# Gate and value products as 15 block products of signed sums, with streamed weights

## What was changed

The twelve blocks of hidden units are taken three at a time, and the six groups of tokens two at a time (1024 tokens, a "super"). A unit is now one gate or one value product of a 3 x 3 grid of weight blocks (hidden by contraction) with a 3 x 2 grid of y blocks (contraction by tokens). It was 18 block products; it becomes 15, each of a signed sum of weight blocks with a signed sum of y blocks. There are 3 supers x 8 units = 24 units. One block product is three matmuls of 128x512 as before.

- The results of a unit come out of sums of the 15 products. Some products accumulate on one another in PSUM; ScalarE copies three states of a bank out per unit, and VectorE reads banks 13 times per unit to add and subtract. The 15 products share two PSUM banks, alternating; six banks now collect outputs.
- The signed sums of weights are made by GpSimd in the first super, one unit ahead, split, stored to HBM, and in the other two supers loaded from there.
- The signed sums of y are made by GpSimd: for the first super during steps 15 to 18 of the attention, for the others during the units of the super before, through HBM. ScalarE makes the hi part, GpSimd the lo part.
- Between the products of a unit, TensorE does the 9 output block products (of the pair of units before).
- Where the phases meet, the products of units 0 and 1 alternate with the last parts of the first MLP.

```diff
-            def gate_or_value(which, n, p, f):
-                if which == 0:
-                    at_least(pe, prod_ready, n - 1)
-                ps = (gate_ps, val_ps)[which][f % 2]
-                for k in range(KD):
-                    hi, lo = (weights(t, which, k, f) for t in (gv_hi, gv_lo))
-                    mm = three_pass(ps[:, :], hi, lo, y_hi[p][:, k, :], y_lo[p][:, k, :], k == 0, k == KD - 1)
...
+            READ_BY = {0: 12, 1: 13, 6: 2, 7: 3, 8: 4, 9: 5, 10: 6, 11: 7, 12: 9, 13: 10, 14: 11}
+            def wait_bank(U, step):
+                if step == 2:
+                    pe.wait_ge(snap_kept, 3 * U + 1)
+                elif step == 3:
+                    pe.wait_ge(bank_read, READS * U + 1)
+                elif step in (4, 5):
+                    pe.wait_ge(snap_kept, 3 * U + step - 2)
+                elif step in READ_BY:
+                    at_least(pe, bank_read, READS * (U - (step < 2)) + READ_BY[step])
...
+            def product(U, step):
+                if U or step > 1:
+                    wait_bank(U, step)
+                wait_operands(U, step)
+                w_hi, w_lo = w_op(U, step)
+                three_pass(product_ps[(PRODUCTS * U + step) % 2][:, :], w_hi, w_lo,
+                           y_ops[:, step, 0, :], y_ops[:, step, 1, :], step in FRESH, True,
+                           skip_group_check=True).then_inc(product_done, 1)
...
+        FILLED = (1, 3, 5, 7, 9, 10, 11, 13, 14)
+            def unit(U):
+                for step in range(PRODUCTS):
+                    product(U, step)
+                    if step in FILLED:
+                        block_i = FILLED.index(step)
+                        out_block(U // 2 - 1, 3 * (U % 2) + block_i // KD, block_i % KD)
...
+        # VectorE, a gate unit; a value unit has the same 13 reads with multiply 0 and 1 and prod_lo 0
+            def gate_unit(v):
+                U = 2 * v
+                prod_lo_part(v - 1, 1)
+                multiply(v - 1, 2)
+                read_w(U)
+                prod_lo_part(v - 1, 2)
+                multiply(v - 1, 3)
+                read_01(U)
+                read_10(U)
+                prod_lo_part(v - 1, 3)
+                multiply(v - 1, 4)
+                read_00(U)
+                prod_lo_part(v - 1, 4)
+                read_11(U)
+                result(U, 0)
+                multiply(v - 1, 5)
+                result(U, 1)
+                prod_lo_part(v - 1, 5)
+                read_both(U)
+                for i in range(2, 6):
+                    result(U, i)
...
+        # ScalarE, a gate unit
+                snap_first(U)
+                prod_hi_part(v - 1, 2)
+                snap_second(U)
+                prod_hi_part(v - 1, 3)
+                snap_third(U)
+                if w_here:
+                    w_hi_part(U + 1, 0)
+                prod_hi_part(v - 1, 4)
+                if w_here:
+                    w_hi_part(U + 1, 1)
+                if u == 0:
+                    for p in range(8, 12):
+                        y_hi_part(p, s)
...
+        # GpSimd, after the attention
+            for U in range(ALL_UNITS):
+                s, u = U // UNITS + 1, U % UNITS
+                if U + 1 < UNITS:
+                    add_weights(U + 1)
+                    w_lo_parts(U + 1)
+                if U < UNITS:
+                    for f in range(*WO_IN_UNIT.get(u, (0, 0))):
+                        wo_lo_part(f)
+                if s < SUPERS:
+                    for i in range(*SUMS_IN_UNIT.get(u, (0, 0))):
+                        sum_y(s, i)
+                    if u == UNITS - 1:
+                        for p in range(PRODUCTS):
+                            y_lo_part(p, s)
```

More of the change, by code:

```diff
@@ L269, in loads_of, with y_lo_slot, w_op, w_lo_slot @@
             return per * (n // 2 + 1) if isinstance(n, int) else (n - b % 2) * (per // 2) + per
[L271 to L291, removed]
+        def y_lo_slot(p):
+            return y_plain[:, p, 1, :]
+        def w_op(U, p):
+            i = OP_OF_STEP[p]
+            return w_ops[:, U % 2, i, 0, :], w_ops[:, U % 2, i, 1, :]
+        def w_lo_slot(U, i, n=1):
+            return w_plain[:, U % 2, i:i + n, 1, :]
+        def prod_slot(q, part):
+            i = q % 7
+            return prods_front[:, i, part, :] if i < 4 else prods_back[:, i - 4, part, :]
+        def prod_plain(q, part):
+            i = q % 7
+            return prods_front_plain[:, i, part, :] if i < 4 else prods_back_plain[:, i - 4, part, :]
+        def first_unit(U):
+            return U % UNITS == 0
+        def made_here(U):
+            return 0 <= U < UNITS
+        OP_OF_STEP = (0, 1, 6, 7, 8, 9, 2, 3, 10, 11, 12, 4, 5, 13, 14)
+        FRESH = (0, 1, 4, 5, 10, 11, 12)
+        A20, A22, A01, A11, A02, A10, A00, A12, A21 = range(M3 * KD)
+        RESULTS = ((2, 0), (2, 1), (0, 0), (1, 1), (1, 0), (0, 1))
+        RAW_Y = {2: (0, 0), 3: (2, 1), 8: (1, 0), 9: (1, 1)}
+        SUM_OF_STEP = {14: 0, 4: 1, 6: 2, 13: 3, 5: 4, 7: 5, 0: 6, 1: 7, 10: 8, 11: 9, 12: 10}
+        SUMS_IN_UNIT = {2: (0, 3), 3: (3, 5), 4: (5, 7), 5: (7, 9), 6: (9, 11)}
+        WO_IN_UNIT = {1: (0, 3), 2: (3, 5), 3: (5, 7), 4: (7, 9), 5: (9, 11), 6: (11, 12)}
+        RESULT_READ = (6, 7, 10, 11, 12, 13)
+        FIRST_Y = 15
+        FILLED = (1, 3, 5, 7, 9, 10, 11, 13, 14)
+        LAST = 6 * (ALL_UNITS // 2) - 1
         block = ctx.enter_context(nc.Block())
@@ new lines, in store_out @@
+            def store_out(s, n):
+                for j in range(KD):
+                    e = (2 * s + n) * KD + j
+                    if j < 2:
+                        sp.wait_ge(out_kept_act, (2 * s + n) * 2 + j + 1)
+                    else:
+                        sp.wait_ge(out_kept_dve, 2 * s + n + 1)
+                    sp.dma_start(out[j * P:(j + 1) * P, s * SUPER + n * GT:s * SUPER + (n + 1) * GT], out_sb[:, e % 4, :])\
+                      .then_inc(out_stored[e % 4], 16)
+            store_yt(TILES - B - 2)
@@ L382, in _ @@
[L382 to L395, removed]
-            sp.wait_ge(stored, 16 * (GROUPS - 1 + KD))
+            load_w_raw(1)
+            store_w_and_go_on(0)
+            sp.wait_ge(mlp1_done, TILES - B + 1)
+            sp.wait_ge(lnt_done, 2 * TILES)
+            load_wo(0)
@@ new lines, in _ @@
+            store_yt(TILES - B)
+            store_w_and_go_on(1)
+            for i in range(BLOCKS - KD, BLOCKS):
+                store_yt(i)
+            sp.wait_ge(mlp1_done, BLOCKS)
+            load_wo(1)
+            load_y_raw(1)
+            for U in range(2, ALL_UNITS):
+                s, place = U // UNITS + 1, U % UNITS
+                if U < UNITS:
+                    store_w_and_go_on(U)
+                if UNITS <= U + 1 < ALL_UNITS:
+                    load_w(U + 1)
+                if s < SUPERS:
+                    if place == 1 and s > 1:
+                        load_y_raw(s)
+                    store_sums(s, place)
+                    if place == UNITS - 1:
+                        load_y_ops(s)
+                if U > UNITS and place == 2:
+                    for n in range(2):
+                        store_out(s - 2, n)
@@ L399, in _ @@
+            for n in range(2):
+                store_out(SUPERS - 1, n)
+            for i in range(4):
+                sp.wait_ge(out_stored[i], 16 * len(range(i, 2 * KD * SUPERS, 4)))
         @block.gpsimd
@@ new lines, in sum_y @@
+            def sum_y(s, i):
+                (b00, b01), (b10, b11), (b20, b21) = ([y_raw[:, k, n * GT:(n + 1) * GT] for n in range(2)] for k in range(KD))
+                to, other = (y_stage[:, (i + n) % 2, :] for n in range(2))
+                pool.wait_ge(y_raw_loaded, 16 * s)
+                if s == 1 and i < 2:
+                    pool.wait_ge(y_first_summed, SUMS + 1)
+                at_least(pool, y_sum_stored[i % 2], 16 * ((SUMS + 1 - i % 2) // 2 * (s - 1) + i // 2))
+                if 1 <= i <= 6:
+                    pool.wait_ge(y_sum_made, SUMS * (s - 1) + i)
+                if i == 9:
+                    nc.gpsimd.tensor_scalar(to, b00, -1.0, None, ALU.mult).then_inc(y_negated, 1)
+                    pool.wait_ge(y_negated, s)
+                    made = add(to, to, b20, ALU.subtract)
+                else:
+                    made = add(to, *((b00, b01, ALU.add), (other, b11, ALU.add), (other, b10, ALU.add),
+                                     (b20, b21, ALU.add), (other, b10, ALU.subtract), (other, b11, ALU.subtract),
+                                     (b01, b11, ALU.add), (b10, b20, ALU.subtract), (b00, b21, ALU.subtract),
+                                     None, (b01, b21, ALU.add))[i])
+                made.then_inc(y_sum_made, 1)
@@ new lines, in prod_hi_part, with keep_out @@
+            def prod_hi_part(v, i):
+                q = 6 * v + i
+                act.wait_ge(prod_ready, q + 1)
+                at_least(act, out_done, q - 6)
```

(229 more changed lines are left out.)

635 lines of the change are left out of this document (349 added, 286 removed).

## What the kernel has to compute

```python
# attention over 4 batches, 8 heads, 768 steps, head size 48
cur = einsum('bhd,bhe->bhde', u * kt, vt)
y[:, :, t] = einsum('bhd,bhde->bhe', rt, state + cur)
state = wt[..., None] * state + einsum('bhd,bhe->bhde', kt, vt)
# first MLP: x is (3072, 384), w_in (384, 1024), w_out (1024, 384)
h = x @ w_in
solu = h * softmax(h)
ln = (solu - mean(solu)) / sqrt(var(solu) + 1e-6) * g_ln
x = ln @ w_out
# second MLP: w_gate and w_val (384, 1536), w_out (1536, 384)
gate = 1 / (1 + exp(-(x @ w_gate)))
val = x @ w_val
return gate * val @ w_out
```

## Where the time went without the edit

| | before |
|---|---|
| time, median of 3 runs | 795.5 us (795.38 to 795.74) |
| time of the profiled execution | 795.78 us |
| its span in the profile | 794.1 us |
| TensorE matmul busy | 781.0 us, 98% |
| TensorE weight load busy | 662.2 us, 83% |
| VectorE busy | 402.9 us, 51% |
| ScalarE busy | 246.5 us, 31% |
| GpSimd busy | 192.3 us, 24% |
| TensorE's share of the chain that ended last | 91% |
| DMA | 58.56 MB, 74 GB/s mean |

### One profiled run, no edit

The page is one execution under the profiler, slowest core; times in us unless marked ns, Lnnn a source line. Parts: engine busy times, 40 slices in busy tenths (PEclk is TensorE's granted clock), DMA queues, the critical chain, the costliest instruction groups (busy, mean ns, idle before and its releaser), DMA issues.

```text
span 794.1 us, 14970 instructions
## 1 busy us (share of the span) xinstructions
PE 781.0 (98%) x6325; PEld 662.2 (83%) x6325; DVE 402.9 (51%) x621; ACT 246.5 (31%) x457; POOL 192.3 (24%) x214
## 2 busy tenths in 40 slices
PE   7989999999999999999999999999999999999998
PEld 7778888888888888888888888888888888888887
DVE  6888888888888987431422232223123222222222
ACT  2373434343434333532322221222212221222122
POOL 5695646363646576200000000000000000000000
PEclk9999999999999999999999999999999999999999
DMA  9732535343444534301101010101010010001001
GB/s 272 214 125 91 170 102 164 108 145 127 128 143 123 188 99 134 130 21 59 35 6 41 0 40 1 40 1 40 0 40 5 35 40 0 0 0 41 1 0 40
DMA packets 24684, 58.56 MB, mean 74 GB/s; under 512 B 2353, under 2 KB 11185, under 8 KB 24625
## 3 DMA queue, kind: packets, MB, share of 16 engines
q1 hardware_dynamic: 24624, 57.71, 22.8%
HBM read 48.26 MB, written 9.44 MB: 73 GB/s over the span
## 4 chain that ended last, share of the span: by engine, by line
PE 91%; DVE 2%; DMA 2%; issue 2%; POOL 2%; ACT 1%; SPq 1%; DVEq 0%; POOLq 0%; ACTq 0%
PE val_ps L903 6%; PE gate_ps L903 6%; PE out_ps L903 6%; PE val_ps L901 6%; PE gate_ps L901 6%; PE out_ps L901 6%; PE out_ps L902 6%; PE val_ps L902 6%; PE gate_ps L902 6%; PE mlp_ps L901 4%; PE h_ps L903 4%; PE h_ps L901 4%; PE h_ps L902 4%; PE mlp_ps L903 4%; PE mlp_ps L902 4%; PE scores_ps L964 3%
## 5 line engine op out<-in xcount | busy, mean ns | idle before, releaser
L859 DVE TENSOR_TENSOR prod<-gate,val_ps 128x512 f32<-128x512 f32 x71 | 48.8, 688 | 253.3 <-ACT gate L610 253.3
L610 ACT ACTIVATE gate<-gate_ps 128x512 f32<-128x512 f32 x71 | 42.5, 598 | 271.3 <-PE val_ps L903 271.3
L863 DVE TENSOR_TENSOR prod_lo<-prod,prod_hi 128x512 fp32r<-128x512 f32 x71 | 49.2, 693 | 72.2 <-ACT prod_hi L622 72.1
L901 PE MATMUL val_ps<-y_hi,gv_hi 128*128 128x512 f32 (+1 forms) x219 | 84.7, 387 | 0.0
L901 PE MATMUL gate_ps<-y_hi,gv_hi 128*128 128x512 f32 (+1 forms) x219 | 84.7, 387 | 0.0
L903 PE MATMUL val_ps<-y_hi,gv_lo 128*128 128x512 f32 (+1 forms) x219 | 84.6, 386 | 0.0
L903 PE MATMUL gate_ps<-y_hi,gv_lo 128*128 128x512 f32 (+1 forms) x219 | 84.6, 386 | 0.0
L901 PE MATMUL out_ps<-prod_hi,wo_hi 128*128 128x512 f32 (+1 forms) x219 | 84.6, 386 | 0.0
L902 PE MATMUL out_ps<-prod_lo,wo_hi 128*128 128x512 f32 (+1 forms) x219 | 84.6, 386 | 0.0
L903 PE MATMUL out_ps<-prod_hi,wo_lo 128*128 128x512 f32 (+1 forms) x219 | 84.6, 386 | 0.0
L902 PE MATMUL val_ps<-y_lo,gv_hi 128*128 128x512 f32 (+1 forms) x219 | 84.6, 386 | 0.0
(11 more groups left out here) (111 smaller groups left out, 1467.8 us busy)
## 6 DMA issues: line engine op xcount, KB each, us to landing
vrk_sb<-in_vrk SPq DMA_DIRECT2D x24, 672.0 KB, 5.9
rk_sb<-in_rk SPq DMA_DIRECT2D x24, 448.0 KB, 5.0
wq_sb<-in_w SPq DMA_DIRECT2D x24, 227.5 KB, 2.8
y_scratch<-yt_sb SPq DMA_DIRECT2D x24, 192.0 KB, 2.7
y_raw<-y_scratch SPq DMA_DIRECT2D x6, 768.0 KB, 4.4
gv_raw<-in_w_gate_val SPq DMA_DIRECT2D x20, 192.0 KB, 5.8
out<-out_sb SPq DMA_DIRECT2D x5, 768.0 KB, 3.5
wo_raw<-in_w_out SPq DMA_DIRECT2D x1, 2304.0 KB, 10.2
```

Source lines behind the costliest of these rows:

```text
L610: nc.scalar.activation(gate[:, i, :], gate_ps[i][:, :], ACT.Sigmoid).then_inc(gate_ready, 1)
L859: nc.vector.tensor_tensor(prod[:, i, :], gate[:, i, :], val_ps[i][:, :], ALU.mult).then_inc(prod_ready, 1)
L863: nc.vector.tensor_tensor(prod_lo[i][:, :], prod[:, i, :], prod_hi[i][:, :].bitcast(fp32), ALU.subtract).then_inc(prod_lo_ready, 1)
L901: nc.tensor.matmul(out_ap, hi, w_hi, start=first, stop=False, skip_group_check=skip_group_check)
```

## Forecast, written ahead of the run

TensorE was taken to bound the kernel where the change acts. 795.5 - 48 + 21 + 5 + 3 gave about 776 us, lowered to 771 because stalls may be counted double where fillers hide them; range 750 to 790.

## Measured

Change in run time: +5.5%.

The kernel takes 839.11 us (837.81 to 841.22) against 795.44 us (795.26 to 795.74): 1.0551 times the time before, 95% interval 1.0529 to 1.0573. It is 43.7 us slower, where 24 us less was forecast.

What follows compares the result with a forecast made beforehand.

Steps and rivals of the forecast that it cites:

- The saving: On TensorE in the gate and value products: 1080 matmuls instead of 1296, 216 fewer at 0.223 us, saving 48 us.
- the GpSimd term: At the two super boundaries, operands from product 8 on are rounded only inside the unit needing them: 5 us back.
- The bank reads: VectorE's 13 reads per unit of two product banks: TensorE waits 1.4 us per gate, 0.4 per value unit, 21 us.
- The term for the meeting of the phases: Where the phases meet, first signed weights and VectorE's row work delay the first products: perhaps 4 us, 3 taken.
- The way to the other side: GpSimd and bank reads pace all 24 units at 18.5 us instead of 16: 60 us back, 805 us; slower 0.05.

## Looking back

### Why the prediction was wrong

**The saving was there.** The prediction took 216 matmuls off TensorE at 0.223 us each, 48 us. Matmuls start every 0.2267 us in undisturbed stretches of both kernels (the 0.223 came from a stretch with 54 half-width matmuls, counted as whole ones), and the last units, with no GpSimd work beside them, take 16.5 and 17.2 us where 24 block products need 16.3 us. So 49 us were saved, and the change had 746.5 us to reach. It took 839.1: it lost 92.6 us on the way, the 49 saved and the 43.7 by which it is slower, where the prediction had allowed 24 to 29.

**The step that failed is the GpSimd term, 5 us.** The prediction counted GpSimd's own time per operand and charged it only at the two super boundaries; otherwise it let the engines run side by side. Measured, the lo parts on GpSimd cost 38 us: with them taken off GpSimd (a second copy by ScalarE in their place, remainders left out) the kernel takes 801.1 us instead of 839.1, with the programs of the other engines but ScalarE as they were. This is the main cause of the slowdown. The unit times show where the 38 us come back: 15.8 us in units 3 and 5; 10.8 in unit 7, the last of the first super; 5.7 in units 8 and 16, the first ones behind the boundaries; 3.8 ahead of the first product; and 1.3 in units 2, 4 and 6. So the term held where it was charged (5.7 us for 5), and some 32 us elsewhere stood at nothing.

Two mechanisms show in those 32 us. In units 3 and 5 it is contention with VectorE, and not GpSimd's load: a multiply with both inputs in SBUF took 7.60 us instead of 0.68 while GpSimd issued six operations without a gap, and TensorE stood for 6.16 us behind it. With a wait put between GpSimd's operations, which gives GpSimd more to do and nobody less, that multiply took 0.68 us, units 3 and 5 together 14.2 us less, and the kernel 832.9 us. The kernel gained only 6.2 us: units 2, 4 and 6 then took 7.8 us more, with VectorE busy in them for 53.4 us instead of 48.6, since it lost its turn in shorter pieces, and the granted clock down to 0.92 in two of them. The layer norm's scaling in the attention steps also took twice as long beside the lo parts, 1577 ns instead of 734 without them. VectorE's bank reads, which have one input in PSUM, took 673 to 694 ns throughout. In unit 7 GpSimd is late: SyncE waited 24.2 us for its last sums, and the operands of the next super were issued behind them. How much of the 38 us is contention in all stays open, since GpSimd's lateness can itself come in part from VectorE in its way.

The Trainium skill says in "SBUF — State Buffer", section "Who interferes with whom", that a VectorE instruction with two SBUF inputs contends with a GpSimd instruction that reads SBUF, and that one with at most one SBUF input outside the two-port modes does not. The trace agrees on who contends (a multiply of 7.60 us, against bank reads of 0.673 to 0.694). The section "SBUF: two separate sides" of the same page of the Trainium skill calls the shared port pair an exclusive lock: whichever of the two starts first has it for the whole instruction, and the other fully blocks. The trace shows it for longer than one instruction: the multiply was kept out through six GpSimd operations, until GpSimd paused.

**Output stores were not in the sum at all.** A super has six output blocks and four buffers in SBUF for them. The prediction did not look at how they share them, nor where their stores to HBM stand in SyncE's program. ScalarE's copies waited for stores that stood behind stores waiting for GpSimd, or behind weight loads, and TensorE idled 9.85 and 6.26 us in units 10 and 18, then ran on at half clock for 7 and 5 us. With only those stores moved up the kernel takes 818.3 us, 20.8 less.

**The first super boundary** cost TensorE 10.2 us in one wait, since SyncE issued the y operands behind GpSimd's last sums, a 4.4 us wait for stored weights to land and 1.9 MB of weight loads. With the operands first the kernel takes 830.6 us, 8.5 less. With GpSimd's lo parts gone that wait went by itself, so this loss is not fully separate from the main one.

**The bank reads were over-priced.** VectorE reads the two product banks 13 times per unit. The prediction gave 1.4 us to a gate unit and 0.4 to a value unit, 21 us in all, and made this its main cost. Undisturbed units lose 17.2 - 16.3 = 0.9 and 16.5 - 16.3 = 0.2 us: 12 x 1.1 = 13 us. Part of the reason is in how VectorE's time was read. Unit 19 of the changed kernel, VectorE in order of time:

```profile
748.65 0.69 DVE L1219 TENSOR_TENSOR prods_back<-prods_back_plain,prods_back 128x512 fp32r<-128x512 f32 x1
749.25 0.68 DVE L1164 TENSOR_TENSOR prods_front_plain<-snaps,product_ps 128x512 f32<-128x512 f32 x1
749.85 0.69 DVE L1214 TENSOR_TENSOR prods_back_plain<-gates,prods_back_plain 128x512 f32<-128x512 f32 x1
```

Each operation lasts 0.69 us, but the next one starts 0.60 us after it. The prediction multiplied lengths; at this distance 22 operations need 13.2 us, not 15.2.

**The term for the meeting of the phases, 3 us, fits as far as it was measured:** the first product starts at 338.9 us, the first gate matmul of the kernel before at 335.6. What units 0 and 1 lose, which share TensorE with the first MLP, was not measured.

**The way to the other side was named, and given 0.05.** The prediction's strongest way to a slower kernel had GpSimd and the bank reads pace the units at 18.5 us and end at 805 us. The direction and the engine were right, and the mechanism was not: no steady pace, but mostly single waits of 5 to 10 us, behind which TensorE also ran at the lower clock for 3 to 7 us.

Of the 92.6 us lost, 57.2 are shown by one kernel: without GpSimd's lo parts and with both changes of SyncE's order it takes 781.9 us, 1.7% less than the kernel before. It moves the same 119.5 MB by DMA as the changed kernel, twice the 58.6 MB of the kernel before, so the traffic by itself is not what made the change slower. About 13 us are the bank reads, read from undisturbed units. The other 22 or so were not taken apart; in that last kernel units 8 and 16 still take 20.3 and 20.4 us, and units 2, 4 and 6, with GpSimd's signed sums beside them, 18.5 to 18.8.

### What to carry to other kernels

Work given to an idle engine is not free when it keeps out an engine that must answer in time: count the operations of VectorE with two SBUF inputs that will run beside a long unbroken run of GpSimd, not GpSimd's busy share. When a change puts TensorE behind in-order engines with two banks of slack, follow every wait of those engines, DMA landings and buffer counts too, since one late store stops all of them. And price an engine's chain by the distance from start to start in the timeline, not by the mean length of an instruction.

### What the runs showed of the hardware

- A VectorE multiply with both inputs in SBUF was kept out by GpSimd for 6.9 us (7.60 instead of 0.68), through six GpSimd operations issued without a gap, and ended 0.54 us after the last of them, behind which GpSimd paused for 0.17 us. In other places of the changed kernel such operations lost less: 0.2 to 0.3 us beside GpSimd operations of 128x128 (0.86 and 0.95 us), and up to 1.1 us in single cases (1.79 us). Why VectorE lost its turn six times over in two places and not in the others stays open.
- A wait of GpSimd on its own last operation is enough of a pause: the same multiply took 0.68 us with it. It is no cure for the kernel, which gained 6.2 of the 38 us that the lo parts cost, as other operations of VectorE then took 1.0 to 2.0 us.
- In the 20 us from 500 us on, which hold an idle time of TensorE of 10.2 us, the mean granted clock was 0.66. The matmuls of 128x512 right behind the wait took 0.80 and 0.63 us instead of 0.39, and this went on for 6 us; the long waits cost more than their length.
- VectorE operations of 128x512 that last 0.69 us by the profile start 0.60 us apart in a row without waits (748.65, 749.25 and 749.85 us).
